# Reordering TensorE's work inside the attention slots, and normalising by parts

## The edit

Two parts. VectorE adds EPS and takes the reciprocals in two instructions each: all 128 rows of the first four columns, and the upper 64 rows of the fifth, in place of all rows of all five. On TensorE, in slots with no DFT step (1, 2, 3, 5, 9 and 13, called pair slots here), unit 4 runs right behind unit 3 and no longer between the last transposes and the first numerator. In slots with step A, S0 and C0, or S1 and C1, run together ahead of the first numerator; before, C0 or S1 stood between the two numerators and C1 behind the second. CX stays behind the second.

```diff
@@ dve_finish
-        nc.vector.tensor_scalar(den[:, :], nd[:, :, D], EPS, None, ALU.add).then_inc(den_done, 1)
+        parts = ((slice(0, P), slice(0, MT)), (slice(TAIL, P), slice(MT, MT + 1)))
+        for rows, ts in parts:
+            last = nc.vector.tensor_scalar(den[rows, ts], nd[rows, ts, D], EPS, None, ALU.add)
+        last.then_inc(den_done, 1)
         dve.wait_ge(den_done, n + 1)
-        nc.vector.reciprocal(rden[:, :], den[:, :]).then_inc(rden_done, 1)
+        for rows, ts in parts:
+            last = nc.vector.reciprocal(rden[rows, ts], den[rows, ts])
+        last.then_inc(rden_done, 1)
@@ pe_slot
         pe_unit(pe, g, 3)
+        pair = a_ is None and b_ is None
+        if pair:
+            pe_unit(pe, g, 4)
...
         pe_transpose(pe, l, 4)
-        pe_unit(pe, g, 4)
+        if not pair:
+            pe_unit(pe, g, 4)
...
-        if a_ is not None and a_[1] == 0:
-            pe_stepA(pe, a_[0], "S0")
+        if a_ is not None:
+            for name in (("S0", "C0"), ("S1", "C1"))[a_[1]]:
+                pe_stepA(pe, a_[0], name)
...
         pe_num(pe, l, 0)
-        if a_ is not None:
-            pe_stepA(pe, a_[0], ("C0", "S1")[a_[1]])
...
         pe_num(pe, l, 1)
         if a_ is not None and a_[1] == 1:
-            pe_stepA(pe, a_[0], "C1")
             pe_stepA(pe, a_[0], "CX")
```

## What the kernel has to compute

```python
def phi(x):
    proj = np.einsum('bhsd,df->bhsf', x, w_phi)
    proj = proj - np.max(np.abs(proj), axis=-1, keepdims=True)
    return np.concatenate([np.exp(proj), np.exp(-proj)], axis=-1)
q_p, k_p = (phi(q), phi(k))                     # q, k, v: (4, 8, 576, 64)
kv = np.einsum('bhsf,bhsd->bhfd', k_p, v)
z = np.sum(k_p, axis=2)
num = np.einsum('bhsf,bhfd->bhsd', q_p, kv)
den = np.einsum('bhsf,bhf->bhs', q_p, z)[..., None] + 1e-06
attn = num / den
...
X = np.fft.fft(np.fft.fft(x, axis=1), axis=2)   # x: (4, 576, 512)
u = x + np.real(X)
un = (u - mean(u)) / sqrt(var(u) + 1e-6)
y = u + np.maximum(un @ w_ch1, 0.0) @ w_ch2     # and a second such MLP, without the DFT
```

## Baseline

| what | value |
|---|---|
| time, median of 3 runs (lowest, highest) | 1069.33 us (1069.12, 1071.22) |
| profiled execution: time / span of its trace | 1071.22 / 1069.3 us |
| TensorE busy, share of the span | 1046.8 us, 98% |
| VectorE, ScalarE, GpSimd busy | 63%, 49%, 36% |
| TensorE busy in 100 to 250 us | 49.77, 49.85 and 49.37 of each 50 us |
| TensorE waits in the slots: for ScalarE's q copy (slot 5), for ScalarE's exponential (slot 14), for VectorE (slots 7 and 11) | 1.46, 0.63, 0.2 and 0.2 us |
| TensorE's longest wait in the tail | 7.4 us |
| one denominator addition, one reciprocal on VectorE | 0.16, 0.19 us |

### Profiler output for the unedited kernel

How to read it: one execution, slowest core, us unless ns; L and a number is a source line. 1 busy time by engine, 2 the same in 40 slices (tenths; PEclk the granted TensorE clock), 3 DMA queues, 4 the chain that set the end, 5 groups by cost and what they waited for, 6 DMA issues and landing times.

```text
span 1069.3 us, 17439 instructions
## 1 busy us (share of the span) xinstructions
PE 1046.8 (98%) x6294; PEld 968.1 (91%) x6294; DVE 673.9 (63%) x1153; ACT 527.9 (49%) x958; POOL 387.3 (36%) x367
## 2 busy tenths in 40 slices
PE   8999999999789999999999999999999999999998
PEld 8999999999678998898998998988998899999897
DVE  5675776785886546845567545865558655664443
ACT  5666566675444445443464444544454444543341
POOL 4413333242464236334262424514435224532210
PEclk9999999999889999999999999999999999999999
DMA  5242121210122221221212221221213221132201
GB/s 138 68 107 67 35 68 40 62 46 12 35 84 79 79 73 56 70 78 44 77 61 66 72 79 43 77 79 58 61 60 136 62 79 59 59 121 80 62 15 59
DMA packets 68626, 72.47 MB, mean 68 GB/s; under 512 B 24256, under 2 KB 49088, under 8 KB 68544
## 3 DMA queue, kind: packets, MB, share of 16 engines
q1 hardware_dynamic: 68384, 71.30, 22.6%
q10 hardware_dynamic: 160, 0.07, 0.0%
HBM read 66.10 MB, written 4.72 MB: 66 GB/s over the span
## 4 chain that ended last, share of the span: by engine, by line
PE 65%; DVE 4%; issue 1%; ACT 1%; ACTq 0%; DVEq 0%
PE bank L1069 34%; PE bank L1046 30%; DVE stats L1349 2%; PE bank L1005 1%; DVE hid L1323 1%; DVE w1op L1245 1%; DVE part_s L1293 0%; ACT w1op L1240 0%; DVE xn L1369 0%; ACT hid L1319 0%; DVE xall L1378 0%; DVE mv L1354 0%; DVE rstd L1363 0%; ACT part_a L1276 0%; ACTq L1306 0%
## 5 line engine op out<-in xcount | busy, mean ns | idle before, releaser
L1069 PE MATMUL bank<-w2op,hid 128*128 128x512 f32 x1728 | 427.9, 392 | 4.6 <-DVE hid L1323 4.6
L1069 PEld LDWEIGHTS bank<-w2op,hid 128*128 128x128 f32 x1728 | 323.1, 188 | 61.4 <-issue 4.9
L1046 PE MATMUL bank<-x_T,w1op 128*128 128x384 f32 x1152 | 208.7, 336 | 0.0
L1046 PEld LDWEIGHTS bank<-x_T,w1op 128*128 128x128 f32 x1152 | 201.7, 188 | 3.9
L1210 POOL TENSOR_TENSOR w_sums<-st_w 128x256 f32<-128x256 f32 x48 | 46.0, 959 | 407.6 <-DVE w1op L1245 407.6
L1046 PE MATMUL bank<-x_B,w1op 128*128 128x384 f32 x864 | 177.1, 340 | 0.1
L1046 PEld LDWEIGHTS bank<-x_B,w1op 128*128 128x128 f32 x864 | 152.8, 189 | 9.2 <-ACT w1op L1240 0.4
L1258 DVE TENSOR_TENSOR w2op<-st_w,w2op 128x1024 fp32r<-128x1024 f32 x48 | 66.6, 1388 | 99.4 <-ACT w2op L1254 99.4
L1323 DVE SCALAR_TENSOR_TENSOR hid<-part_s,hid 128x384 fp32r<-128x384 f32 x141 | 95.5, 704 | 37.3 <-ACT hid L1319 37.1
L1319 ACT ACTIVATE hid<-part_s 128x384 fp32r<-128x384 f32 x141 | 72.9, 524 | 28.4 <-DVE part_s L1293 28.1
L393 POOL TENSOR_TENSOR qk_lo<-rawqk,qk_hi 128x640 fp32r<-128x640 f32 x28 | 42.8, 1551 | 121.1 <-ACT qk_hi L387 121.1
(11 more groups left out here) (168 smaller groups left out, 1621.6 us busy)
## 6 DMA issues: line engine op xcount, KB each, us to landing
st_w<-w1a SPq DMA_DIRECT2D x24, 512.0 KB, 3.4
st_w<-w2a SPq DMA_DIRECT2D x24, 512.0 KB, 3.7
st_w<-w1b SPq DMA_DIRECT2D x24, 512.0 KB, 3.4
st_w<-w2b SPq DMA_DIRECT2D x24, 512.0 KB, 3.7
rawqk<-qkT SPq DMA_DIRECT2D x16, 288.0 KB, 3.8
rawqk<-qkT SPq DMA_DIRECT2D x16, 256.0 KB, 4.1
v<-v SPq DMA_DIRECT2D x16, 256.0 KB, 3.2
out<-xall SPq DMA_DIRECT2D x16, 256.0 KB, 2.1
```

The source lines that it names most:

```text
L1046: last = nc.tensor.matmul(dst, w1op[g % 2][:, a, W1OP.index(w), c, :], xop[x][:, b, c, :], start=name in ("M2", "M1", "M7") and k_ == 0, s ...
L1069: last = nc.tensor.matmul(acc[t0 + t][:, :], hid[name, g % 2][:, x, P * t:P * (t + 1)], w2op[g % 2][:, y, j, :], start=first and k_ == 0, ...
```

## On the chip

New time over old: 1.0105, so slower.

| | median, us | executions | lowest, highest |
|---|---|---|---|
| before, run beside it | 1070.28 | 4 | 1069.12, 1071.79 |
| changed | 1081.39 | 4 | 1080.82, 1082.98 |
| ratio | 1.0105 | 95% interval 1.0086 to 1.0125 | |

The change costs 11.1 us (1081.39 - 1070.28). The profiled execution has a span of 1079.8 us against 1069.3 us. The ratios and intervals are those on record and are not the quotients of the medians shown.

The account below looks back on a forecast made before the run. The prediction took the kernel to be bound by TensorE where the change acts, and summed 4.2 + 3.3 + 0.9 + 1.0 + 1.7 = 11.1 us, about 1080 us. It forecast 1079.5 us, range 1074 to 1085 us, slower 0.92.

Parts of the forecast that it names:

- Unit 4 out of the gap ahead of the numerator: Six pair slots: without unit 4 TensorE waits for ScalarE's copy of the last transposes, 0.7 us each, 4.2 us.
- nothing that is won: Whole kernel: no gain expected; slot 5's wait is for a transfer that the order does not touch.
- C0, an output of the DFT's step A, ahead of ScalarE's row copies: Slots 8 and 12: C0's bank is freed by row copies behind the exponential; TensorE waits 1.65 us twice, 3.3 us.
- S1 ahead of the transposed-x copies: Slot 14: S1 would start at 238.07 but needs copies that end at 238.91, 0.9 us.
- The split of VectorE's small instructions: Four more VectorE instructions a slot cost only in slots 7, 11, 13 and the tail's finishes, about 1 us.
- Clock lost behind a 1.65 us wait: Slots 8 and 12: a lower granted clock behind one of the two waits, as after slot 5's, 1.7 us.
- The case on the other side: ScalarE and VectorE run ahead, TensorE's waits vanish or shrink: 1069 us; chance of faster 0.03, within 0.2% 0.05.

## Afterwards

### Why the prediction was right

The outcome was forecast with its size: 1079.5 us and slower, against 1081.39 us measured, 11.1 us over before. That the forecast sum is 11.1 us too is partly luck, as the terms below show. The main cause is that the new order takes away work that had covered TensorE's waits for ScalarE. TensorE has no slack in the attention slots, so each uncovered wait goes into the time whole: six slots with unit 4 moved, two with C0 and one with S1 moved are 8.7 us longer in all (0.55 us of it comes back), and the divided VectorE instructions go with about 2.9 us more, of which 0.55 us lie in the MLP and are not explained. The moves shorten nothing.

**Unit 4 out of the gap ahead of the numerator: 0.7 us a slot, 4.2 us. Right.** In the changed kernel the slots 1, 2, 9 and 13 are 0.70, 0.70, 0.70 and 0.69 us longer and slot 3 0.56 us. With the move alone the kernel took 1074.21 us against 1069.65, ratio 1.0037 (1.0025 to 1.0049). What I left out is that the delay of the first three slots meets the wait for ScalarE's copy in slot 5, which itself waits for a transfer: that wait shrank from 1.46 to 0.91 us, so 0.55 us came back, where the prediction saw nothing that is won.

**C0, an output of the DFT's step A, ahead of ScalarE's row copies: 1.65 us, twice. Right.** The waits are 1.59 us each, the slots 1.83 and 1.84 us longer. With only the outputs of step A moved (C0 here, S1 and C1 in another slot) the kernel took 1076.48 us against 1069.65, ratio 1.0054 (1.0037 to 1.007); with ScalarE's row copies also made ahead of its exponential, ratio 1.0005 (0.9992 to 1.0019) against its own runs of before. So the bank waited for copies that take 0.73 us, only because they stood behind a 2.2 us exponential in ScalarE's order.

**S1 ahead of the transposed-x copies: 0.9 us. Right.** The wait is 0.82 us and the slot 1.00 us longer, in every kernel in which S1 was moved.

**The split of VectorE's small instructions: 1 us. Too small by about three times.** The step that failed is the size of this term. With only the additions and reciprocals divided the kernel took 1073.94 us against 1069.65 (ratio 1.004, 1.0021 to 1.0059). A second addition on 64x1 elements takes as long as the first on 128x4, two of them 0.34 us where one took 0.16; a finish (the additions, reciprocals and scaling of one head) is 0.33 us longer, the two of a slot 0.66 us (in the tail, from the first addition of the last two finishes to VectorE's next work, 3.79 us before and 4.45 after). Slots 7 and 11, where TensorE already waited 0.23 and 0.15 us for VectorE, are 0.57 and 0.67 us longer there; in slot 13, which I had named too, TensorE has no wait for VectorE. The tail pays for four finishes and not for two: from the first of the four to the third VectorE takes 13.66 instead of 13.23 us, and the last two are the 0.66 us; TensorE's wait grew by the 1.10 us of both. And in the MLP one wait for VectorE is 0.96 instead of 0.41 us, in the traces of all three kernels with the split and of none of the five without. That is 2.9 us (0.57 + 0.67 + 1.10 + 0.55). The Trainium skill, "VectorE: DVE Perf Modes", section on the TRN2 errata, says that VectorE and ScalarE instructions with an SBUF source run slower by a fixed cost per instruction, which many small ones pay each time; the two reciprocals, which read SBUF, agree (0.35 us where one took 0.19). The additions read a PSUM bank, and two take twice the time of one as well.

**Clock lost behind a 1.65 us wait: 1.7 us. Not shown.** No trace here has a lower clock behind the waits of slots 8 and 12: it is 1.00 in the 10 us behind all four (two in the changed kernel, two in the kernel with only step A's outputs moved). The fall behind slot 5's wait, which I had taken as the pattern, does not come each time: it is there behind 1.46, 1.63 and 1.99 us in three executions, and missing behind 1.61 and 1.55 us in two others of the same TensorE order in that slot. It stretched slot 5 of the profiled execution of before by about 1.6 us (slot 5 took 17.07 us there with a wait of 1.46 us, and 15.61 with a wait of 1.61 us in the kernel with the split alone, where the clock stayed at 1.00), and is missing in the changed kernel's, whose wait is 0.91 us. So in the slots of the two traces the clock term has the other sign: 10.5 us between the spans are 12.1 us without that stretch. The sum came out right because the clock term was too high (1.7 us against none) by about as much as the split term was too low (1.0 against 2.9 us).

Behind the slots the clock did differ. In the 40 us around the end of the tail's wait and the start of the MLP the granted clock was 0.79 in the changed kernel and 0.83 in the kernel before and in the three with one part alone. From the end of that wait to the MLP's first transposes the changed kernel took 39.77 us and the kernel before 39.10. Whether the clock costs these 0.67 us is not shown: with unit 4 alone moved, at 0.83, the same stretch took 39.59 us, and with the split alone 38.94.

What each wait does to the clock over many executions stays open: with only step A's outputs moved 5 of 8 executions had a mean clock below 0.993, with the row copies ahead as well 6 of 12, and of the kernel before 6 of 20 beside the first of these and 12 of 23 beside the second. The mean does not tell where the clock fell: the changed kernel's profiled execution is at 0.992 with no fall in its slots.

**Slot 10's 0.44 us** belong to none of the parts. There ScalarE waits for a transfer of q and k, and TensorE for ScalarE; the wait is 0.31 us in the changed kernel, 0.36 with the split alone, and 0.58 and 0.45 us in the kernels of before with the row copies first, with and without step A's outputs moved. It is missing with unit 4 alone moved, with step A's outputs alone moved, and in the changed kernel with the row copies first.

Together: 4.05 for unit 4 (0.70 for four slots and for slot 5 before what comes back, 0.56 for slot 3), less the 0.55 that came back, 3.67 for C0, 1.00 for S1, 2.9 for the split and 0.44 for slot 10 make 11.5 of the 12.1 us. The rest is the 0.67 us ahead of the MLP's first transposes, to which no part could be put down.

**The case on the other side**, that ScalarE and VectorE would run ahead and release the copies early, failed: both were released by work that comes later in their fixed order, the last copy by TensorE's own last transposes 0.4 us earlier, the row copies by the exponential.

### What to carry to other kernels

Where an engine has almost no idle time, look at what stands between each producer and the consumer of its copy: a small piece of work that seems movable may be what hides another engine's 0.7 us, and the trace of before gives the price of moving it (end of the copy less the time at which the consumer could start). Before an output is moved ahead, follow its bank back to the last reader in that reader's own order; if a long instruction stands in front of a short reader, swap them first, which here brought the ratio from 1.0054 (1.0037 to 1.007) to 1.0005 (0.9992 to 1.0019). Dividing a tiny instruction in two to touch fewer elements doubled its cost here (0.16 to 0.34 us), and the chain at the end of the stage paid for it in four finishes.

### What the runs showed that was not expected

- The same wait of TensorE does not always bring a lower clock: behind waits of 1.46 to 1.99 us in slot 5 the granted clock was 1.00 in two traces and 0.83, 0.83 and 0.66 over the next 10 us in three (in before over 80 to 90 us). The Trainium skill, "TensorE: Matmul & The Clock Gate", Part 1, says of the ramp at a kernel's start that one and the same kernel meets it after a different count of matmuls from run to run; no run here shows that of the start, but these five traces show a like variation behind a wait in mid-kernel. For a reader of one profile this means that a stretch of low clock has to be taken out before two spans are compared: it was 1.6 us here, more than one part of this change costs.
- The wait in the MLP that grew by 0.55 us stands some 430 us behind the last instruction that was changed; one pair of VectorE instructions took 1.56 instead of 1.02 us there. The kernels with the split have 64 more VectorE instructions ahead of it; why that should matter was not tested and stays open.
- TensorE's wait at its first projections, for VectorE's split of q and k, was 0.46 to 1.59 us in different executions, with unchanged code ahead of it; the projections began between 8.19 and 8.54 us all the same, since the instructions ahead of the wait ended at different times.
